# A linear-attention kernel whose first chunk is written out ahead of its loop, with a reordered prelude

## What was changed

TensorE's chunk takes a third argument, and its first call stands ahead of the loop, without slot logits, the transposes and gathering of the slot work, and the first transposes of output; the loop then runs five times instead of six. The signals that this work would have raised are raised by hand. The tiles that only this work read are no longer cleared. The clears of the PSUM banks of the output, of the state increments and of the first score bank, done by ScalarE, become matmuls of the identity into those banks by TensorE, ahead of the transposes of the powers. The large clear of x_t on ScalarE is gone, and its copies, query scalings and clears of the scores stand in another order. The first loads are issued in another order, u is loaded by ScalarE's queue, phi later by SyncE's. On GpSimd the clear of the later rows follows the constants, and on VectorE the clears for phi and the slot work follow the first masks. TensorE computes the first unit's scores before it transposes the second unit's keys.

```diff
--- before.py
+++ after.py
@@ -223,8 +223,8 @@
         x_cleared = sem("x_cleared")
         room_cleared = sem("room_cleared")
         rows_cleared = sem("rows_cleared")
+        keys_cleared = sem("keys_cleared")
         rows_cleared_late = sem("rows_cleared_late")
-        ps_cleared = sem("ps_cleared")
         const_step = sem("const_step")
         vchain = sem("vchain")
         powers_done = sem("powers_done")
@@ -325,9 +325,6 @@
             sp.wait_ge(cleared, 1)
             for half, rows in enumerate(HEAD_ROWS):
                 sp.dma_start(w_sb[rows, :], w_t[half]).then_inc(decay_in, 16)
-            for half, rows in enumerate(HEAD_ROWS):
-                sp.dma_start(u_sb[rows, :], u.rearrange("(a h d) -> h d a", h=2, d=D)[half],
-                             allow_slow_non_contiguous=True).then_inc(u_in, 16)
 
             def load_rows(c, hp):
                 n = HP * c + hp
@@ -363,13 +360,22 @@
                 part = slice(KE // 2 * half, KE // 2 * (half + 1))
                 sp.dma_start(w2_of(e)[:, part], w2[e].rearrange("(p k) d -> p k d", p=P)[:, part]).then_inc(w2_in[e], 16)
 
-            for hp in range(2):
-                load_rows(0, hp)
-                load_keys_first(hp)
+            sp.wait_ge(keys_cleared, 1)
+            load_keys_first(0)
+            load_rows(0, 0)
+            load_vals(0, 0)
+            load_keys_first(1)
+            load_rows(0, 1)
             for hp in range(HP):
                 load_rows(*later(0, hp, 2))
                 load_keys(*later(0, hp, 2))
-                load_vals(0, hp)
+                if hp + 1 < HP:
+                    load_vals(0, hp + 1)
+            sp.wait_ge(cleared, 2)
+            for odd in range(2):
+                for half, rows in enumerate(HEAD_ROWS):
+                    sp.dma_start(phi_sb[odd][rows], phi.rearrange("(a h d) s -> h d a s", h=2, d=D)[half ^ odd]
+                                 ).then_inc(phi_in, 16)
             for hp in range(HP):
                 load_rows(*later(1, hp, 2))
                 load_keys(*later(1, hp, 2))
@@ -434,8 +440,6 @@
                 steps[0] += 1
                 pool.wait_ge(const_step, steps[0])
 
-            nc.gpsimd.memset(rows_t[32:64, 2:HP], 0.0).then_inc(rows_cleared_late, 1)
-            pool.wait_ge(rows_cleared_late, 1)
             chained(nc.gpsimd.memset(ident[:, :], 0.0))
             chained(nc.gpsimd.affine_select(out=ident[:, :], in_=ident[:, :], compare_op=ALU.not_equal, fill=1.0,
                                             base=0, pattern=[[-1, P]], channel_multiplier=1))
@@ -451,6 +455,8 @@
                                (slice(SECOND // 2, SECOND), slice(D, SECOND))):
                 own = slice(rows.start, rows.stop) if rows.start != SECOND // 2 else cols
                 chained(nc.gpsimd.tensor_copy(swap[rows, cols], ident[rows, own]))
+            nc.gpsimd.memset(rows_t[32:64, 2:HP], 0.0).then_inc(rows_cleared_late, 1)
+            pool.wait_ge(rows_cleared_late, 1)
 
             def times_keys(c, hp):
                 n = HP * c + hp
@@ -509,11 +515,9 @@
         def _(sc):
             sc.wait_ge(cleared, 1)
             nc.scalar.activation(small[:, 4:8], small[:, 0:4], ACT.Exp)
-            sc.wait_ge(cleared, 2)
-            for odd in range(2):
-                for half, rows in enumerate(HEAD_ROWS):
-                    sc.dma_start(phi_sb[odd][rows], phi.rearrange("(a h d) s -> h d a s", h=2, d=D)[half ^ odd]
-                                 ).then_inc(phi_in, 16)
+            for half, rows in enumerate(HEAD_ROWS):
+                sc.dma_start(u_sb[rows, :], u.rearrange("(a h d) -> h d a", h=2, d=D)[half],
+                             allow_slow_non_contiguous=True).then_inc(u_in, 16)
 
             def copy_ya(n, hp):
                 sc.wait_ge(y_mm, n + 1)
@@ -616,15 +620,16 @@
             nc.scalar.activation(powers_n[:, :, :].rearrange("p a (h e) -> p a h e", e=D),
                                  x_ps[:, :].rearrange("p (a h e) -> p a h e", h=2, e=SECOND)[:, :, :, 0:D],
                                  ACT.Copy).then_inc(powers_n_done, 1)
-            clear(y_ps[:, :], 2 * BANK).then_inc(ps_cleared, 1)
-            clear(inc_ps[:, :], 2 * BANK).then_inc(ps_cleared, 1)
-            for i in range(2):
+            second_queries(0, 0)
+            copy_first_keys(0)
+
+            def clear_scores(i):
                 clear(scores[i][:, :, :, :].rearrange("p h b t -> p (h b t)"), BANK).then_inc(room_cleared, 1)
-            copy_first_keys(0)
-            second_queries(0, 0)
+
+            clear_scores(0)
             second_queries(0, 1)
             copy_first_keys(1)
-            clear(x_t[:, :, :, :].rearrange("p a b t -> p (a b t)"), HP * B * P).then_inc(x_cleared, 1)
+            clear_scores(1)
             chunk(0, True)
             chunk(1, False)
             with sc.Fori(2, CH - 1) as c:
@@ -723,11 +728,8 @@
             nc.vector.memset(small[:, 0:4], 0.0)
             nc.vector.memset(u_sb[:, :], 0.0)
             nc.vector.memset(w_sb[:, :], 1.0).then_inc(cleared, 1)
-            nc.vector.memset(rows_t[32:64, 0:2], 0.0)
-            nc.vector.memset(keys_first[32:64, :], 0.0).then_inc(rows_cleared, 1)
-            for odd in range(2):
-                last = nc.vector.memset(phi_sb[odd][:, :, :], 0.0)
-            last.then_inc(cleared, 1)
+            nc.vector.memset(keys_first[32:64, :], 0.0).then_inc(keys_cleared, 1)
+            nc.vector.memset(rows_t[32:64, 0:2], 0.0).then_inc(rows_cleared, 1)
             chained(nc.vector.memset(powers[0:PAIR, :, :, SUB:SUB + 1], 1.0))
 
             ve.wait_ge(decay_in, 2 * 16)
@@ -737,6 +739,9 @@
             chained(last)
             for i in range(LOGS):
                 n = 2 ** i
+                if i == LOGS - 1:
+                    ve.wait_ge(u_in, 2 * 16)
+                    nc.vector.tensor_tensor(uw[0:PAIR, :], u_sb[0:PAIR, :], w_sb[0:PAIR, :], ALU.mult).then_inc(uw_done, 1)
                 nc.vector.tensor_tensor(
                     powers[0:PAIR, :, :, SUB + 1 + n:SUB + 1 + 2 * n], powers[0:PAIR, :, :, SUB + 1:SUB + 1 + n],
                     powers[0:PAIR, :, :, SUB + n:SUB + n + 1].broadcast_to([PAIR, 2, HP, n]), ALU.mult)
@@ -749,8 +754,6 @@
                     last.then_inc(powers_done, 1)
                     ve.wait_ge(powers_done, 1)
 
-            ve.wait_ge(u_in, 2 * 16)
-            nc.vector.tensor_tensor(uw[0:PAIR, :], u_sb[0:PAIR, :], w_sb[0:PAIR, :], ALU.mult).then_inc(uw_done, 1)
             for hp in range(2):
                 ve.wait_ge(keys_first_in[hp], 32)
                 nc.vector.tensor_tensor(keys[hp][0:PAIR], keys_first[0:PAIR, hp],
@@ -759,14 +762,6 @@
             nc.vector.memset(keys_n[:, :, :, :, D:SECOND], 0.0).then_inc(gap_cleared, 1)
             nc.vector.tensor_tensor(w_128[0:PAIR, :], powers[0:PAIR, 0, :, P], powers[0:PAIR, 0, :, P], ALU.mult)
             nc.vector.memset(state_a[:, :, :, :], 0.0).then_inc(x_cleared, 1)
-            nc.vector.memset(x_sb[:, :, 0:DM], 0.0)
-            nc.vector.memset(x_sb[:, :, DM:XC], 1.0)
-            for tile in (lg_sb, p_sb, disp):
-                nc.vector.memset(tile[:, :], 0.0)
-            nc.vector.memset(ones[:, :], 1.0)
-            nc.vector.memset(acc[:, :], 0.0)
-            nc.vector.memset(OLD_PEAK, FAR).then_inc(x_cleared, 1)
-
             def copy_yb(n, hp):
                 ve.wait_ge(y_mm, n + 1)
                 nc.vector.tensor_copy(x_t[0:PAIR, hp, :, SUB:P],
@@ -839,6 +834,13 @@
 
             ve.wait_ge(const_step, MASKS)
             mask_scores(0, 0)
+            for odd in range(2):
+                last = nc.vector.memset(phi_sb[odd][:, :, :], 0.0)
+            last.then_inc(cleared, 1)
+            nc.vector.memset(x_sb[:, :, DM:XC], 1.0)
+            nc.vector.memset(ones[:, :], 1.0)
+            nc.vector.memset(acc[:, :], 0.0)
+            nc.vector.memset(OLD_PEAK, FAR).then_inc(x_cleared, 1)
             chunk(0, True)
             chunk(1, False)
             with ve.Fori(2, CH - 1) as c:
@@ -1053,7 +1055,10 @@
                                                 x_sb[:, b, cols], start=True, stop=True)
                     last.then_inc(gather_mm, 1)
 
-            def chunk(w, chunk_values):
+            def turn_identity(into, times):
+                nc.tensor.matmul(into, ident[:, :], ident[:, :].unsqueeze(1).broadcast_to([P, times, P]), start=True, stop=True)
+
+            def chunk(w, chunk_values, first):
 
 
                 for hp in range(HP):
@@ -1078,7 +1083,9 @@
                     pe.wait_ge(ya_done, w + hp)
                     output_front(hp)
 
-                    if hp == 0:
+                    if first:
+                        pass
+                    elif hp == 0:
                         slot_logits(range(HP)).then_inc(lg_mm, 1)
                     elif hp == 1:
                         pe.wait_ge(p_done, w)
@@ -1086,40 +1093,47 @@
```

(33 more changed lines are left out.)

## The program it belongs to

```python
def _attn_ref(r, k, v, w, u):            # B, H, S, D = 4, 8, 768, 48
    for t in range(S):
        kt, vt, rt = (k[:, :, t], v[:, :, t], r[:, :, t])
        cur = np.einsum('bhd,bhe->bhde', u[None] * kt, vt)
        y[:, :, t] = np.einsum('bhd,bhde->bhe', rt, state + cur)
        state = w[None, :, :, None] * state + np.einsum('bhd,bhe->bhde', kt, vt)
...
def _moe_ref(x, phi, w1, w2):            # E = 8, 4 slots each
    logits = x @ phi
    d = softmax of logits over the tokens; slot_input = d.T @ x
    slot_out[e] = relu(slot_input[e] @ w1[e]) @ w2[e]
    return (softmax of logits over the slots) @ slot_out
...
def _moe2_ref(x, w_in, w_out):
    r = np.maximum(x @ w_in, 0.0)
    return (r * r) @ w_out
```

## Where the time went without the edit

| what | value |
| --- | --- |
| median of three runs | 388.05 us |
| the profiled execution, its own time | 388.25 us |
| its span in the trace | 386.5 us |
| TensorE (PE) busy | 366.0 us, 95% |
| VectorE (DVE) busy | 243.9 us, 63% |
| ScalarE (ACT) busy | 203.5 us, 53% |
| GpSimd (POOL) busy | 58.5 us, 15% |
| TensorE busy from 0 to 15.8 us of the span | 4.88 us |
| first pass of TensorE's loop | 15.86 to 36.67 us |
| later passes | about 17 us each |
| chain that ended last, TensorE's share | 92% |

### One profiled run, no edit

The page is one execution under the profiler, slowest core; times in us unless marked ns, Lnnn a source line. Parts: engine busy times, 40 slices in busy tenths (PEclk is TensorE's granted clock), DMA queues, the critical chain, the costliest instruction groups (busy, mean ns, idle before and its releaser), DMA issues.

```text
span 386.5 us, 13059 instructions
## 1 busy us (share of the span) xinstructions
PE 366.0 (95%) x5256; PEld 326.8 (85%) x5256; DVE 243.9 (63%) x445; ACT 203.5 (53%) x388; POOL 58.5 (15%) x81
## 2 busy tenths in 40 slices
PE   1698999999998999999999999999999999999996
PEld 1587888888886135799999999999999999999996
DVE  7645777767774812688875557665656575566662
ACT  3644566666552112787655556555655555565552
POOL 6635445555400300000000000000000000000000
PEclk9999999999999799999999999999999999999999
DMA  5827999999967699400020002000200020002002
GB/s 125 254 68 207 313 337 327 331 332 350 379 257 257 245 412 398 158 3 1 2 81 0 3 0 83 0 0 0 81 0 0 0 81 0 0 0 81 2 0 81
DMA packets 21781, 50.72 MB, mean 131 GB/s; under 512 B 3776, under 2 KB 14784, under 8 KB 21376
## 3 DMA queue, kind: packets, MB, share of 16 engines
q1 hardware_dynamic: 20928, 50.34, 37.9%
q10 hardware_dynamic: 832, 0.10, 0.2%
HBM read 45.71 MB, written 4.72 MB: 130 GB/s over the span
## 4 chain that ended last, share of the span: by engine, by line
PE 92%; DVE 2%; issue 2%; SPq 2%; DMA 1%; POOL 1%; DVEq 0%; ACT 0%
PE out_ps L1253 50%; PE score_ps L988 6%; PE h_ps L1235 6%; PE wide L1167 3%; PE turn_ps L979 3%; PE y_ps L1020 3%; PE inc_ps L998 3%; PE y_ps L1015 3%; PE wide L1189 3%; PE x_ps L1006 2%; PE inc_ps L1045 2%; PE out_ps L1272 2%; PE inc_ps L1052 1%; DMA keys_in<-in_rkv_n 1%; SPq L341 1%
## 5 line engine op out<-in xcount | busy, mean ns | idle before, releaser
L1253 PE MATMUL out_ps<-w_lo,act_hi 128*128 128x384 f32 x372 | 125.0, 336 | 0.0
L1253 PE MATMUL out_ps<-w_hi,act_hi 128*128 128x384 f32 x372 | 124.6, 335 | 0.0
L1253 PE MATMUL out_ps<-w_hi,act_lo 128*128 128x384 f32 x372 | 124.3, 334 | 0.0
L947 DVE TENSOR_TENSOR act<-relu_h 128x512 f32<-128x512 f32 x96 | 66.4, 692 | 71.9 <-ACT relu_h L695 71.9
L695 ACT ACTIVATE relu_h<-h_ps 128x512 f32<-128x512 f32 x96 | 57.5, 599 | 87.5 <-PE h_ps L1235 87.5
L1253 PEld LDWEIGHTS out_ps<-w_lo,act_hi 128*128 128x128 f32 x372 | 69.8, 188 | 3.8
L1253 PEld LDWEIGHTS out_ps<-w_hi,act_lo 128*128 128x128 f32 x372 | 69.9, 188 | 0.0
L1253 PEld LDWEIGHTS out_ps<-w_hi,act_hi 128*128 128x128 f32 x372 | 69.8, 188 | 0.0
L952 DVE TENSOR_TENSOR act_lo<-act,act_hi 128x512 fp32r<-128x512 f32 x96 | 66.5, 692 | 4.6 <-ACT act_hi L698 1.0
L698 ACT ACTIVATE act_hi<-relu_h 128x512 fp32r<-128x512 f32 x96 | 60.8, 633 | 3.8
L1235 PE MATMUL h_ps<-mix_t,gin 128*128 (+1 forms) x96 | 37.2, 391 | 0.1
(11 more groups left out here) (173 smaller groups left out, 429.1 us busy)
## 6 DMA issues: line engine op xcount, KB each, us to landing
w_sb<-in_w SPq DMA_DIRECT2D x16, 768.0 KB, 6.3
w_room<-in_w SPq DMA_DIRECT2D x8, 768.0 KB, 8.5
rows_t<-in_rk_t SPq DMA_DIRECT2D x48, 96.0 KB, 4.8
vals<-in_rkv_n SPq DMA_DIRECT2D x24, 192.0 KB, 4.2
keys_in<-in_rkv_n SPq DMA_DIRECT2D x22, 192.0 KB, 5.3
out_dram<-y_sb SPq DMA_DIRECT2D x5, 768.0 KB, 3.5
w_early<-in_w SPq DMA_DIRECT2D x4, 768.0 KB, 8.3
w_w<-in_w SPq DMA_DIRECT2D x4, 768.0 KB, 6.4
```

The costliest lines, as they stand in the source:

```text
L947: nc.vector.tensor_tensor(act[f % 2][:, :], relu_h[f % 2][:, :], relu_h[f % 2][:, :], ALU.mult).then_inc(act_done, 1)
L1253: last = nc.tensor.matmul(out_ps[t][:, 0:DM], a[f % 4][:, tok], w[:, f], start=(f == 0 and i == 0), stop=(f == NF - 1 and i == 2))
```

## On the chip

The edit cost 1.3% of the run time.

The changed kernel took 392.35 us, the median of six runs (391.4 to 396.12); the kernel before, beside it, 388.24 us (386.82 to 390.49). The ratio, formed over the single executions and not from the two medians (which give 1.0106), is 1.0129, 95% interval 1.0082 to 1.0176: slower by 1.3%. The profiled execution was the slowest of the six, 396.12 us with a span of 393.6 us, against 388.25 and 386.5 us before.

The account below looks back on a forecast made before the run. It took the recurrence to be bound by TensorE. Gains of 3.0 + 2.1 + 0.6 + 3.7 = 9.4 us, against one 1.34 us stop for instructions, made 8.1 us less: 380.0 us, range 376.8 to 383.6.

Parts of the forecast that it names:

- The start: Ahead of the first scores: banks filled by idle TensorE and ScalarE's clears gone bring them 3.0 us earlier, at about 9.9.
- TensorE's early speed: First two scores and output matmuls between: filling keeps TensorE busy, so fast times come already, saving twice 1.03 and about 0.6 us.
- The slot work: First chunk, on the chain: slot logits 1.73 us, gathering 1.15 and transposes about 0.8 drop out, together 3.7 us.
- the shorter units would hold: Recurrence units: ScalarE, VectorE and GpSimd have 2.2 to 2.6 us of work in 3.4, so shortened units should hold.
- A second body met for the first time should bring such a stop again: Written-out code: TensorE stops for instructions once more, as it did for 1.34 us in its first pass through the chunk.
- its strongest way to the other side: First chunk: gaps keep TensorE at slow times throughout, some 12 us more, 392 us; slower had a chance of 0.02.

## Looking back

### Why the prediction was wrong

**The main cause.** TensorE waits for its own code, and its clock falls behind the waits: in the profiled execution 7.3 us more of stops and 8.0 us of lower clock stand against 8.3 us saved. With only the first chunk written out ahead of the loop and the prelude left as it was, the kernel took 395.5 us against 387.45, 2.1% slower, although 3.7 us of work were removed. With only the prelude changed and all chunks in one loop it took 383.44, 1.1% faster by the ratio over the single executions. Both together, the change, gave 392.35 against 388.24, 1.3% slower by the same measure. The two parts account for it: the quotients of their medians are 1.0208 and 0.9897, the product is 1.0102, and the changed kernel's is 1.0106. Written out, the first chunk is one body and the loop another, and TensorE meets both for the first time. In the changed kernel it stood still in the middle of runs of matmuls for 2.58, 3.40 and 1.96 us, with nothing in the profile to wait for, while the queue that brings instructions carried nine pieces of 16 KB instead of five. TensorE went on 2.6 or 2.7 us after a piece had started to arrive each time, and in all six traces each of the 30 stops in the middle of matmuls ends 2.3 to 3.2 us after such a start. Writing out one chunk more brought 14 pieces and 400.26 us.

**The start.** The prediction had the first scores 3.0 us earlier. They came 2.4 us earlier (10.49 instead of 12.90) and the second ones 3.3 us (13.56 instead of 16.84). Right in kind, a little large.

**TensorE's early speed.** It expected the fast times for the first two scores because TensorE fills the banks beforehand. Right: 1.10 us each instead of 1.98, 0.88 less where it expected 1.03. In the first output matmuls it expected 0.6 less and got 0.46 (0.82 instead of 1.28); these stand behind the second scores, not between the two. The filling kept TensorE busy from 3.62 us on.

**The slot work.** It took off 3.7 us for slot logits, transposes and gathering in the first chunk. The rows are gone from the trace, so this term stands. It also said that the shorter units would hold, and they did: after the second scores TensorE waited 0.3 us for another engine up to 62 us.

**The step that failed.** "A second body met for the first time should bring such a stop again": it set the price of new code at one stop of 1.34 us, the only one it saw in the chain of the kernel before. The stops between 12 and 62 us went from 1.9 to 9.2 us, 7.3 more. Three things were missed. First, one body can stop TensorE several times. With its code in place a pass of the loop takes 16.4 us for five pieces' worth of code, one piece in 3.3 us; through new code the nine pieces started to arrive 5.5 us apart on average (16.8 to 60.8 us), stops and slow stretches included. In the kernel before, the first pass took 20.8 us, with slow matmuls and slot work, its pieces came 4.9 us apart (18.3 to 37.7 us), and the stop was only 1.34 us. That this slower pass hid the rest, and that the change removed just this slack, fits these numbers but was not tested alone. Second, the loop's first pass moved to where w1, the experts' first weights, is loaded as well. With the w1 loads moved out of the recurrence, the stops behind 30 us fell from 6.1 to 3.3 us and the third chunk began 7.4 us earlier (one trace each). Third, the sum put what a stop does to the clock at nothing.

The Trainium skill, "Runtime: NRT & Kernel Launch", section "Instruction fetch mechanics", says that code comes in blocks of 16 KiB and that TensorE's instruction memory holds 128 KiB. The trace agrees with the blocks, and with a body of five pieces not being fetched again. The page also calls the cost of a block "mostly hidden", and says that kernels prefer full unrolling where possible, since a taken branch can force a fetch. Here the runs decide otherwise: the loop's branch back over five pieces brought no fetch and 0.3 us of idle time, and four more blocks of straight code brought 7.3 us more of stops.

**What the stops do to the clock.** The prediction spoke of gaps that slow TensorE only as its strongest way to the other side, 392 us, and gave slower a chance of 0.02. That its 392 us lies beside the measured 392.35 is luck: the gaps were real, but came from missing code and not from shortened units, and TensorE was fast at the start of the chunk. Behind the long stops the granted clock fell to 0.50 (1.2 GHz) for 20 to 25, 36 to 42 and 53 to 56 us. Over 12 to 62 us its mean was 0.83, which is 8.5 us (50 times 0.17). TensorE stood still for 1.0 us of the slow stretches, so the clock cost about 8.0; before, none was recorded there. The Trainium skill, "TensorE: Matmul & The Clock Gate", section "What's actually happening", names the same two levels, 1.2 and 2.4 GHz; the trace agrees. This part differs from run to run: the six spans went from 388.9 to 393.6 us as the mean clock went from 0.982 to 0.970. Span times one minus the clock is 7.0 and 11.8 us, and what is left is 381.9 and 381.8 us, the same (the other four give 381.9 to 382.4). The kernel before lost 3.5 us (386.5 times 0.009) and has 383.0 left. So by this estimate the stops alone would have left the changed kernel about 1 us faster, and the lower clock behind them made it slower.

**The sum, for the profiled execution.** From the second scores to the third chunk's first scores: 36.8 us before, minus 3.7 slot work, minus 1.3 for matmuls that are fast from the start (0.9 in the scores, 0.4 to 0.5 in the output matmuls behind them), plus 7.3 of stops, plus 8.0 of clock, is 47.1; measured 47.1. With the start 3.3 us earlier, the third chunk came 7.0 us later, and the span ended 7.1 us later. Put shortly: 8.3 us saved, 7.3 lost to stops, 8.0 lost to the clock. In the typical run about 4 us less went to the clock.

What remains open is whether a slower first pass alone, or code fetched during an idle time, would have avoided the stops; the run with the changed prelude and one loop (stops of 2.29 and 1.47 us) shows only that the earlier start adds about 2.5 us of them. Open too is what delays a piece: the one that ended the stop of 3.40 us started to arrive 0.8 us after TensorE had stopped.

### What to carry to other kernels

Before writing out a loop's first pass, price the code, and not by one stop: compare the loop's first pass with its later ones (here 20.8 against 16.4 us) and look at the packets of the instruction queue in each, since every new body here brought such stops again, and more of them where the other transfers were dense. Work saved by a special first pass has to exceed that; a prelude can be shortened without it, and that part alone gained 1.1%. Count an unexplained stop of TensorE in the middle of a run of matmuls twice, once for itself and once for the lower clock that may follow it.

### What the runs showed of the hardware that was not expected

- A stop for code ends 2.3 to 3.2 us after a 16 KB piece starts to arrive, in 30 stops of six traces, while the piece itself is on its way for about 1 us (0.9 to 1.7).
- Straight through new code, one piece of TensorE's code came every 5.5 us (changed kernel, 16.8 to 60.8 us) and every 4.3 us with the w1 loads away (16.1 to 50.8 us); TensorE, with its code in place, gets through one in 3.3 us. The two means have TensorE's stops and slow stretches in them, so they are no limit of the transfers.
- A stop of 1.96 us, at 49.7 us, was followed by a fall to a clock of 0.50 at about 53 us; one of 1.50 us in the run with the w1 loads later was not, and the clock stayed at 1.00 from 28 to 54 us.
- The first matmuls took double time before (1.98 us) while the granted clock was recorded as 1.00. The packed trace has no clock entry ahead of 21.56 us, which is where the double times end (after the change 8.52 us, and the matmuls are fast from there). So at the start of a trace the duration of known matmuls tells more of TensorE's speed than the recorded clock.
